# Attention and two MoE layers: the second score half before the transpose, and the scaled threshold on ScalarE

### Which function is being tuned?

```python
def _attn_ref(q, k, v):                       # (4, 8, 576, 64) each
    scores = scale * np.matmul(q, k.transpose(0, 1, 3, 2))
    kth = np.partition(scores, -32, axis=-1)[..., -32:-31]
    scores = np.where(scores >= kth, scores, -1e9)
    scores = scores - np.max(scores, axis=-1, keepdims=True)
    attn = np.exp(scores)
    attn = attn / (np.sum(attn, axis=-1, keepdims=True) + 1e-09)
    return np.matmul(attn, v)
...
x = attn_out as 2304 rows of 512
x = elu(x @ w_in) @ w_out                     # 512 -> 2048 -> 512
...                                           # routing to one of 8 experts
out[rows of e] = gate * (relu(x[rows of e] @ w1[e]) @ w2[e])
```

### Which lines change?

On TensorE and on ScalarE, the second half of the scores (`score(G, 1)` and its copy) changes places with the transpose (`turn` and its copy). The product of the threshold with 2^100 leaves VectorE; ScalarE makes it in an activation of its own, ahead of `x_high` and `drop`, and `drop` waits for that.

```diff
@@ TensorE, a slot
                 for step in mlp_steps(s, 0):
                     mlp(*step)
+                if G is not None:
+                    score(G, 1)
                 back = s - 4
                 if 0 <= back < NT:
                     turn(back)
-                if G is not None:
-                    score(G, 1)
                 for step in mlp_steps(s, 1):
                     mlp(*step)
@@ ScalarE
+            def scaled(T):
+                wait(act, thr_done, T + 1)
+                act.activation(thr[:, T % 2, 1:2], thr[:, T % 2, 0:1], ACT.Copy, scale=BIG).then_inc(thr_scaled, 1)
+
             def drop(T):
-                wait(act, thr_done, T + 1)
+                wait(act, thr_scaled, T + 1)
                 wait(act, tr_done, T - 2)
...
                 if 0 <= s - 1 < NT:
                     bias(s - 1)
+                if 0 <= s - 2 < NT:
+                    scaled(s - 2)
                 if 0 <= s - 5 < NT and ends_group(s - 5):
                     x_high(group_of(s - 5))
                 if 0 <= s - 2 < NT:
                     drop(s - 2)
                 for step in mlp_steps(s, 0):
                     mlp(*step)
+                if G is not None:
+                    score_evac(G, 1)
                 back = s - 4
                 if 0 <= back < NT:
                     turned(back)
-                if G is not None:
-                    score_evac(G, 1)
@@ VectorE
             def threshold(T):
                 chain.until(("meet", T))
                 wait(dve, dropped, T - 1)
-                chain.mark(dve.tensor_reduce(thr[:, T % 2, 0:1], top[:, T % 2, 49:66], AX_X, ALU.max),
-                           ("threshold", T))
-
-            def scaled(T):
-                chain.until(("threshold", T))
-                dve.tensor_scalar(thr[:, T % 2, 1:2], thr[:, T % 2, 0:1], BIG, None, ALU.mult).then_inc(thr_done, 1)
+                dve.tensor_reduce(thr[:, T % 2, 0:1], top[:, T % 2, 49:66], AX_X, ALU.max).then_inc(thr_done, 1)
...
                 if summed is not None:
                     total(summed)
-                if old is not None:
-                    scaled(old)
                 if summed is not None:
                     reciprocal(summed)
```

More of the change, by code:

```diff
@@ L179, in attention_moe_program @@
             sem("thr_done"), sem("dropped"), sem("mask_done"), sem("exp_done"), sem("rec_done"))
-        negated = sem("negated")
+        negated, thr_scaled = sem("negated"), sem("thr_scaled")
         tr_done, pt_evac, pv_done = sem("tr_done"), sem("pt_evac"), sem("pv_done")
```

### What does the profiler show before the change?

The page is one execution under the profiler, slowest core; times in us unless marked ns, Lnnn a source line. Parts: engine busy times, 40 slices in busy tenths (PEclk is TensorE's granted clock), DMA queues, the critical chain, the costliest instruction groups (busy, mean ns, idle before and its releaser), DMA issues.

```text
span 1178.8 us, 24895 instructions
## 1 busy us (share of the span) xinstructions
PE 1105.8 (94%) x7703; PEld 873.2 (74%) x7703; DVE 924.5 (78%) x3453; ACT 739.0 (63%) x1817; POOL 603.5 (51%) x704
## 2 busy tenths in 40 slices
PE   5567899999999999999999999999999999999997
PEld 2344777777688778768877876888977788888886
DVE  6999999999999888999988899993168655536341
ACT  5667886787678567767856876873453444535331
POOL 5798887766766665776666567662000111111211
PEclk9877999999999999999999999999999999999999
DMA  7302011200002110000211000000071365326301
GB/s 244 88 9 64 8 26 26 51 25 7 7 16 54 26 45 16 7 8 16 62 24 40 16 7 7 23 9 1 18 286 32 135 230 193 135 84 229 138 29 42
DMA packets 84009, 73.06 MB, mean 62 GB/s; under 512 B 60518, under 2 KB 64614, under 8 KB 83888
## 3 DMA queue, kind: packets, MB, share of 16 engines
q1 hardware_dynamic: 77712, 56.11, 15.3%
q0 software_dynamic: 3520, 10.75, 2.7%
q10 hardware_dynamic: 2656, 4.74, 1.1%
HBM read 62.14 MB, written 10.22 MB: 61 GB/s over the span
## 4 chain that ended last, share of the span: by engine, by line
PE 81%; DVE 9%; issue 4%; ACT 3%; SPq 1%; DMA 0%; POOL 0%; ACTq 0%; DVEq 0%; POOLq 0%
PE mlp L713 21%; PE mlp L704 17%; PE pv_ps L681 6%; PE sc L652 6%; PE tp L661 4%; PE tp L849 4%; DVE top L1221 3%; PE tp L850 3%; PE tp L853 3%; PE sc L822 3%; PE sc L831 3%; PE sc L823 3%; DVE larger_of L1230 3%; PE prep_ps L625 2%; PE mlp L806 2%
## 5 line engine op out<-in xcount | busy, mean ns | idle before, releaser
L538 POOL TENSOR_TENSOR probs<-scores,probs 128x576 f32<-128x576 f32 x144 | 204.0, 1416 | 205.7 <-ACT probs L959 205.6
L713 PE MATMUL mlp<-g,wout 128*128 128x320 f32 (+1 forms) x1024 | 275.7, 412 | 0.0
L1221 DVE MAX8 top<-larger_of 128x8 f32<-128x288 f32 x576 | 247.0, 449 | 4.5 <-ACT negmax L966 2.0
L713 PEld LDWEIGHTS mlp<-g,wout 128*128 128x128 f32 x1024 | 185.8, 190 | 61.6 <-issue 19.5
L1230 DVE MATCH_REPLACE8 larger_of<-top,larger_of 128x288 f32<-128x288 f32 x432 | 189.2, 443 | 0.0
L704 PE MATMUL mlp<-x_h,win_h 128*128 128x256 f32 (+1 forms) x512 | 165.0, 322 | 12.0 <-ACT mlp L1032 10.1
L704 PE MATMUL mlp<-x_h,win_l 128*128 128x256 f32 (+1 forms) x512 | 152.6, 298 | 0.0
L704 PE MATMUL mlp<-x_l,win_h 128*128 128x256 f32 (+1 forms) x512 | 152.4, 298 | 0.0
L952 ACT COPY scores<-sc 128x288 f32<-128x288 f32 x288 | 102.9, 403 | 55.3 <-PE sc L652 47.6
L1221 DVE MAX8 top<-smaller_of 128x8 f32<-128x288 f32 x288 | 131.7, 457 | 0.0
L982 ACT COPY probs_t<-tp 128x640 f32<-128x640 f32 x144 | 98.8, 686 | 48.2 <-PE tp L662 46.7
(11 more groups left out here) (226 smaller groups left out, 2135.0 us busy)
## 6 DMA issues: line engine op xcount, KB each, us to landing
w_exp<-in_moe_w SPq DMA_DIRECT2D x16, 2048.0 KB, 13.2
raw_q<-in_q SPq DMA_DIRECT2D x64, 64.0 KB, 2.1
raw_k<-in_k SPq DMA_DIRECT2D x32, 128.0 KB, 2.3
vals<-in_v SPq DMA_DIRECT2D x32, 128.0 KB, 2.4
g<-in_moe_w_in SPq DMA_DIRECT2D x8, 512.0 KB, 5.0
wout<-in_moe_w_out SPq DMA_DIRECT2D x1, 4096.0 KB, 17.1
x_rows<-g ACTq DMA_DIRECT2D x12, 256.0 KB, 2.0
x_rows<-g ACTq DMA_DIRECT2D x8, 192.0 KB, 2.1
```

The costliest lines, as they stand in the source:

```text
L538: pool.tensor_tensor(pr, scores[:, T % NSC, :], pr, ALU.subtract).then_inc(mask_done, 1)
L713: mm = pe.matmul(mlp_ps[bank_][:, 0:NB[blk]], wout[:, c, i * P:(i + 1) * P], g[:, c * NB[blk]:(c + 1) * NB[blk]], start=(c == 0), stop=(c ...
L1221: ins = dve.max(ranks(T, half, 8 * r, 8 * r + 8), folds(T, half))
```

### How fast was the old version?

| What | Before |
|---|---|
| median of 3 runs | 1181.87 us |
| profiled execution: its time / its span | 1180.56 us / 1178.8 us |
| TensorE (PE) products, busy | 1105.8 us, 94% |
| VectorE (DVE), busy | 924.5 us, 78% |
| ScalarE (ACT), busy | 739.0 us, 63% |
| GpSimd (POOL), busy | 603.5 us, 51% |
| TensorE's waits in 200:800 for ScalarE's row work (L1032) | 8.3 us, 7 times, longest 1.8 us |
| VectorE's waits in 30:190: for negmax (L966), for scores (L952) | 1.3 us, 1.2 us, once each |
| one negmax activation (ScalarE, 128x1) at 98.98 us | 0.20 us |
| the two score copies of a slot (ScalarE) at 640.02 us | 0.70 us |

### Did it help?

Change in run time: +0.66%.

The changed kernel takes 1188.78 us (median of 4 runs, 1188.29 to 1191.49), against 1181.67 us before (4 runs, 1181.23 to 1182.28): ratio 1.0066, 95% interval 1.0052 to 1.0080. It is 7.1 us slower.

What follows compares the result with a forecast made beforehand. VectorE was taken to bound the attention part from about 40 to 187 us, TensorE from there to about 830 us. The terms -0.5 - 0.5 - 2.4 + 2 gave -1.4 us, so 1180.5 us, 8 in 10 between 1177.0 and 1184.0.

Steps and rivals of the forecast that it cites:

- no difference beyond 0.2%: Whole kernel: the time stays within 0.2% of before, chance 0.46, against faster 0.36 and slower 0.18.
- the price of ScalarE's extra activation: ScalarE, every tile: about 0.20 us plus 0.03 us wait; where TensorE waits for row work 0.23 us each, 2 us in all.
- the instruction that it loses: VectorE's early stretch: the removed product runs inside the sum's latency before the reciprocal, so only 0 to 0.5 us saved.
- The plain reckoning: VectorE's early stretch: 0.14 us less in each of about thirty tiles, 4 us, before allowing for overlap.
- The exchange on TensorE: TensorE's stretch: products behind the transpose are shorter, the transpose pays most; 0.04 us kept in some 60 slots, 2.4 us saved.
- The half microsecond hoped for from earlier scores: VectorE's early stretch: the earlier score half may take away part of two waits, 1.3 and 1.2 us; 0.5 us saved.
- The forecast's way to slower: Transposed copy behind two score copies: weighting products wait 0.1 us in 50 slots, 1187 us; slower had chance 0.18 overall.

### Why was the prediction wrong?

The forecast was 1180.5 us, between 1177.0 and 1184.0 us, with no difference beyond 0.2% as the likeliest case; 1188.78 us was measured, 7.1 us slower than before.

**The main cause is the product with 2^100 on ScalarE.** With the swap kept and that product left on VectorE, the kernel took 1179.88 us; with both it took 1188.78 us. Alone, without the swap, the product on ScalarE made it 1186.19 us. And few of the 144 products make half of it: when VectorE made only those fifteen that fall into slots in which ScalarE also copies and squares finished rows (row slots), the kernel took 1184.27 us, 4.5 us less; sixteen such activations added to the kernel before, in the row slots, made it 1185.07 us beside 1181.95 us.

**The step that failed is the price of ScalarE's extra activation.** The forecast had about 0.23 us for each of seven waits of TensorE for the row work, 2 us in all. By the times it was 4.2 us without the swap and 8.9 us with it. The direct wait was sized right and even too high: from the activation before it to `drop` it is 0.22 us longer, three of the seven waits grew from 1.85 to 2.09 us and the others not at all, and their sum in 190:830 went only from 8.3 to 9.0 us. Two things were left out.

- *TensorE's clock.* In three of the row slots TensorE does small transposes and 8-column products, waits some 2 us, and then in most cases runs at half clock for 3.4 us, which costs about 1.7 us (an estimate, half of it). Twelve products behind such a wait took 3.20 us after, and 2.03 us in the same slot before, where the clock held. Between 190 and 1170 us the trace before has two such low stretches, the trace after four, and in the end phase one of double length: by the estimate 6.8 of the 10.9 us by which the two spans differ. The forecast took waits at their length and never looked at the clock behind them, though the trace before shows it at 440.7 and 645.5 us. But it is not the longer wait that brings the clock down: over all eight traces 10 of 12 waits of 1.85 us and 9 of 12 of 2.09 us were followed by a low stretch. The four kernels with an added activation in the row slots have 3.4 to 10.2 us more of low clock, nearly all of it behind 780 us, and the four without have none of it; by what way the activation leads there isn't shown.
- *The early slots.* There VectorE sets the pace, and beside it runs a loop through the other engines: `drop` on ScalarE, mask on GpSimd, exponential, division, transpose on TensorE, its copy, weighting, score, score copy, `x_high` and then `drop` again. The swap puts the second score half with its wait for ScalarE's copies into that loop (6.2 us of new waits of TensorE), the activation puts 0.2 us into it per tile. With the swap alone the 24th tile was ranked 0.07 us later than before, with the activation alone 0.71 us. With both it was 2.88 us in the trace of the whole change, where VectorE waited 3.3 us for `x_high` and the chain that ended last left VectorE for this loop. Keeping the old order up to slot 21 brought the time from 1188.78 to 1186.04 us. The forecast priced the two halves of the change one by one. How much the early slots cost depends on the execution: in another trace with the same early slots the delay was 1.06 us, with the clock at 0.75 in 64.8:98.8, where it was 0.50 in the trace of the whole change.

**What held.** VectorE gains nothing from the instruction that it loses: with the activation alone its early slots stayed at 4.49, 4.67 and 5.09 us. The sum and the reciprocal stand 0.17 us apart with and without the product, because the reciprocal waits for the sum; the removed product had run in that gap. The plain reckoning, thirty early tiles at 0.14 us, would have given 4 us faster. The exchange on TensorE came as forecast too: the products behind the transpose take 1.77 instead of 1.95 us, the transpose behind the score 0.59 instead of 0.44 us, and a slot's sequence 3.12 instead of 3.15 us. The swap by itself was forecast at 2.9 us faster (0.5 and 2.4); measured were 2.1 us, 1179.88 beside 1181.95 us, which is not clear of zero. The half microsecond hoped for from earlier scores in VectorE's stretch did not come: with the swap alone the 24th tile was no earlier.

**The forecast's way to slower** was the weighting products waiting for the transposed copy, 0.1 us in 50 slots, 1187 us. The time came near that, by another way: in 190:830 the trace after shows 0.8 us in four waits ahead of those products. In 30:190 their waits for the copy did grow, from 3.9 to 8.8 us, but with the swap alone they were 6.2 us and the kernel was no slower.

**What stays open.** How many low stretches an execution has differs, and there is one trace of each kernel; so the share of the clock in the 7.1 us between the medians isn't known, only an estimate of that in the 10.9 us between the profiled spans. Like waits are followed by a low stretch in one place and not in another: the wait of 1.85 us before 237.65 us wasn't, and that before 440.78 us in the same trace was. That the activation only shifts in time where such waits fall is a rival that no run tests; no kernel here holds the clock up through such a wait, which would show the share directly. And with the product on VectorE in row slots and early slots the kernel still took 1183.45 us, 3.6 us more than with the swap alone; only one low stretch of that, about 1.7 us, is accounted for.

### What carries over to other kernels?

Moving a small instruction off a busy engine gains only what the instruction adds to that engine's line; one that runs in the gap between two dependent instructions adds nothing, which the timeline shows by their starts. What it costs on the other engine can't be read from that engine's mean load (63% here): half of the cost came from 15 of 144 slots, in some of which a third engine waits for it, and if TensorE is the one that waits, the time at half clock that the trace shows behind such waits belongs in the range. Two changes that each use up slack in the same loop are to be priced together.

### What did the runs show of the hardware?

An activation of one column took 0.193 us (median of 144). In a line of ScalarE, one that depends on nothing near started 0.09 us behind the one ahead of it, and the next, which needed its result, started 0.22 us behind it: the dependence adds 0.13 us. The Trainium skill ("VectorE: DVE Perf Modes", in the section on the TRN2 errata) gives 224 cycles plus one for each element for ScalarE from SBUF to SBUF. At the 1.2 GHz that it states this is an estimate of 188 ns for one column; the trace agrees, with 193 ns.

TensorE fell to 0.50 of its clock behind 19 of 24 waits of 1.85 or 2.09 us, in stretches where it is otherwise 98% busy, and it did so in the end phase at 928 us as well, behind 20 products of 52 columns, four transposes and a wait of 0.87 us; the kernel before goes through the same sequence, with the same wait of 0.87 us, and its clock was 1.00 in 900:940. The Trainium skill ("TensorE: Matmul & The Clock Gate", Part 1) says that the activity window by which the clock is set is free-running and isn't reset when a kernel starts. That would fit like waits with unlike ends; no run here isolates it.
